# Splitting the first head pair in three pieces, and moving bias work from GpSimd to ScalarE, in a banded-attention and expert kernel

**Trace summary.** How to read it: one execution, slowest core, us unless ns; L and a number is a source line. 1 busy time by engine, 2 the same in 40 slices (tenths; PEclk the granted TensorE clock), 3 DMA queues, 4 the chain that set the end, 5 groups by cost and what they waited for, 6 DMA issues and landing times.

```text
span 642.1 us, 9533 instructions
## 1 busy us (share of the span) xinstructions
PE 591.2 (92%) x3238; PEld 519.6 (81%) x3239; DVE 270.3 (42%) x566; ACT 241.5 (38%) x401; POOL 126.7 (20%) x130
## 2 busy tenths in 40 slices
PE   2899998899999999999999999745999999999995
PEld 1899996599899989998998999634787887888884
DVE  5366666544422122212212111684837168456321
ACT  4688875332211111121101111504736277447121
POOL 7979840000000000000000000001421222122121
PEclk9799999999999999999999999955999999999999
DMA  7687621342201000100001030415957259470110
GB/s 274 261 277 297 236 80 55 123 153 98 66 33 50 1 1 0 51 1 0 1 1 49 4 128 0 163 58 181 324 216 262 81 161 361 135 268 29 49 43 26
DMA packets 24708, 73.79 MB, mean 115 GB/s; under 512 B 2863, under 2 KB 3391, under 8 KB 24672
## 3 DMA queue, kind: packets, MB, share of 16 engines
q1 hardware_dynamic: 21584, 65.37, 28.9%
q0 software_dynamic: 2672, 7.62, 3.5%
q10 hardware_dynamic: 416, 0.33, 0.2%
HBM read 67.02 MB, written 7.34 MB: 116 GB/s over the span
## 4 chain that ended last, share of the span: by engine, by line
PE 83%; DVE 7%; issue 4%; POOL 3%; ACT 1%; ACTq 1%; DMA 1%; DVEq 0%; POOLq 0%
PE bank L461 62%; PE bank L1214 4%; PE bank L1226 3%; PE bank L1248 3%; PE bank L1247 2%; DVE wbuf L609 2%; PE bank L935 2%; PE bank L505 2%; PE bank L524 1%; POOL bias L1463 1%; PE bank L533 1%; PE bank L908 1%; PE bank L874 1%; POOL k_parts L1456 1%; DMA xs<-mixed,take 1%
## 5 line engine op out<-in xcount | busy, mean ns | idle before, releaser
L461 PE MATMUL bank<-uT,wbuf 128*128 128x384 f32 x768 | 144.9, 337 | 1.4 <-DVE uT L694 1.4
L461 PE MATMUL bank<-wbuf,hid 128*128 128x512 f32 x576 | 145.1, 396 | 0.0
L461 PEld LDWEIGHTS bank<-uT,wbuf 128*128 128x128 f32 x768 | 136.2, 188 | 6.9 <-DVE uT L694 1.6
L729 DVE SCALAR_TENSOR_TENSOR hid<-bank,hid 128x384 fp32r<-128x384 f32 x64 | 35.7, 558 | 208.4 <-ACT hid L671 208.4
L461 PEld LDWEIGHTS bank<-wbuf,hid 128*128 128x128 f32 x576 | 106.0, 188 | 20.6 <-issue 0.8
L671 ACT ACTIVATE hid<-bank 128x384 fp32r<-128x384 f32 x64 | 31.5, 492 | 226.1 <-PE bank L461 226.1
L461 PE MATMUL bank<-wbuf,xT 128*128 128x512 f32 x360 | 90.9, 403 | 1.7 <-DVE xT L1024 1.7
L461 PE MATMUL bank<-wbuf,hT 128*128 128x512 f32 x360 | 89.8, 398 | 2.4 <-DVE hT L1042 2.2
L461 PEld LDWEIGHTS bank<-wbuf,xT 128*128 128x128 f32 x360 | 68.3, 193 | 15.9 <-issue 2.1
L461 PEld LDWEIGHTS bank<-wbuf,hT 128*128 128x128 f32 x360 | 65.3, 188 | 16.3 <-issue 2.2
L1066 POOL IOTA rev<- 128x96 f32 x1 | 0.3, 294 | 315.8 <-PE bank L461 315.8
(11 more groups left out here) (174 smaller groups left out, 632.8 us busy)
## 6 DMA issues: line engine op xcount, KB each, us to landing
raw<-in_w_dram SPq DMA_DIRECT2D x32, 512.0 KB, 4.6
late_raw<-in_w_dram SPq DMA_DIRECT2D x32, 512.0 KB, 4.7
raw<-in_w_ch_dram SPq DMA_DIRECT2D x16, 512.0 KB, 3.3
k_raw<-in_kT_dram SPq DMA_DIRECT2D x7, 960.0 KB, 4.9
vs<-in_vw_dram SPq DMA_DIRECT2D x8, 715.0 KB, 4.6
q_raw<-in_qT_dram SPq DMA_DIRECT2D x7, 768.0 KB, 7.3
mixed<-x SPq DMA_DIRECT2D x12, 256.0 KB, 2.1
k_raw<-in_kT_dram SPq DMA_DIRECT2D x1, 640.0 KB, 5.1
```

The source lines that it names most:

```text
L461: last = pe.matmul(dst, lhs[a], rhs[b_], start=start and i == 0, stop=stop and i == 2)
L729: dve.scalar_tensor_tensor(hid[i % 2][:, 1, :], bank[3 + i % 2][:, 0:BN], 0.0, hid[i % 2][:, 0, :].bitcast(F32), ALU.max, ALU.subtract).th ...
```

**Timings so far.**

- median of 3 runs: 643.66 us (642.03 to 645.25)
- profiled execution, its own time: 643.74 us
- its span: 642.1 us
- PE busy over the span: 591.2 us (92%)
- DVE / ACT / POOL busy: 270.3 / 241.5 / 126.7 us
- issues: `limits`, k's first piece (ACT's queue): 0.86, 1.30 us
- issues: q's first piece, the rest of k (SP's queue): 0.87, 1.61 us
- first scores matmul: 8.46 us
- first matmul after attention: 105.12 us

**Task.**

```python
rel = pos[:, None] - pos[None, :]
is_global = pos[None, :] < n_global                  # 8
is_local = (rel >= 0) & (rel < n_local)              # 96
dist = where(is_global & ~is_local, n_local, abs(rel))
scores = q @ k.T / sqrt(D) - slopes[h] * dist        # slopes = 2 ** -(h + 1)
x = softmax(where(is_global | is_local, scores, -1e9)) @ v
u = x + ((x.T @ U) @ V).T ;  m = u + relu(u @ w_ch1) @ w_ch2
out[s] = p[e] * relu(m[s] @ w1[e]) @ w2[e]           # one expert e of 8 per token
```

**Patch.** Pair 0 is cut in three pieces of 320 columns of k and 256 of q for each head, each with DMAs of its own. On ACT's queue k's first piece is issued ahead of `limits` (the two numbers n_global and n_local, from which DVE makes flags and distances). DVE makes the low parts of piece 0 before it finishes `dist`, and of piece 1 after it; POOL makes those of piece 2. The biases of heads 2 to 7 leave POOL for ACT: at t = 1 and t = 3 of pairs 0 to 2. POOL splits later pairs by thirds, and ACT casts their q by thirds, at t = 2, 3 and 4 of the pair before. PE waits for each piece at its own group.

```diff
-    FIRST = 2 * STEP
+    PIECE = 2 * STEP
+    PIECES = TB // 2
+    CAST_Q_AT, BIAS_AT = (2, 3, 4), (1, 3)
...
+        def pieces_up_to(n, c):
+
+            return 3 * (PIECES * (n - 1) + c + 1)
...
             sp.dma_start(q_raw[0][:, :, queries_of(0)], qT[0, :, :, queries_of(0)]).then_inc(qk_first, 16)
-            load_qk(0)
+            load_piece(1, qk_second)
+            load_piece(2, qk_in[0])
             load_v(0)
             load_qk(1)
...
                         if n == 0:
                             sp.wait_ge(lo_first, 4)
-                        late_enough(sp, parts, 3 * n)
+                            sp.wait_ge(lo_third, 2)
+                        late_enough(sp, parts, pieces_up_to(n, PIECES - 1))
                         load_qk(n + 2)
...
-                if t == 0:
-                    if n == 0:
-                        pe.wait_ge(lo_first, 2)
+                c, within = divmod(t, 2)
+                if within == 0:
+                    if n > 0:
+                        pe.wait_ge(parts, pieces_up_to(n, c))
+                    elif c < 2:
+                        pe.wait_ge(lo_first, 2 * (c + 1))
                     else:
-                        pe.wait_ge(parts, 3 * n)
-                if g == 2:
-                    pe.wait_ge(lo_first, 4)
+                        pe.wait_ge(lo_third, 2)
...
+            act.dma_start(k_raw[0][:, :, keys_of(0)], kT[0, :, :, keys_of(0)]).then_inc(qk_first, 16)
             act.dma_start(limits[:, :], limits_of).then_inc(limits_in, 16)
-            act.dma_start(k_raw[0][:, :, 0:FIRST], kT[0, :, :, 0:FIRST]).then_inc(qk_first, 16)
...
             with act.If(path(act)):
+                act.wait_ge(qk_second, 32)
+                split_piece(1)
                 act.wait_ge(dist_done, 1)
                 for h in range(2):
-                    act.activation(bias[:, h, :], dist[:, :], ACT.Copy, scale=slope(h)).then_inc(bias_first, 1)
+                    prepare_bias(h)
+                act.wait_ge(qk_in[0], 32)
+                split_piece(2)
                 for g in range(GROUPS + TURN_LAG):
                     if g >= TURN_LAG:
                         keep_turned(g - TURN_LAG)
                     if g < GROUPS:
                         exponentials(g)
-                        if g == 0:
-                            split_rest()
-                        if g % TB == 0 and g // TB + 1 < PAIRS:
-                            split_q(g // TB + 1)
+                        n, t = divmod(g, TB)
+                        if t in CAST_Q_AT and n + 1 < PAIRS:
+                            split_q(n + 1, CAST_Q_AT.index(t))
+                        if t in BIAS_AT and 2 * n + 2 < H:
+                            prepare_bias(2 * n + 2 + BIAS_AT.index(t))
...
             link(dve.scalar_tensor_tensor(reach, rel, nl, far, ALU.is_ge, ALU.max))
+            split_piece(0)
             link(dve.scalar_tensor_tensor(reach, reach, out_of_reach, rel, ALU.mult, ALU.add))
             dve.scalar_tensor_tensor(dist[:, :], key, nl, reach, ALU.max, ALU.min).then_inc(dist_done, 1)
...
             with dve.If(path(dve)):
+                split_piece(1)
                 for g in range(GROUPS + HALF + 2):
                     if g < GROUPS:
                         score(g)
-                        if g == 1:
-                            split_rest()
...
-                pool.tensor_copy(k_parts[:, par, 0, :, :], k_raw[par][:, :, :]).then_inc(parts, 1)
-                pool.wait_ge(parts, 3 * n - 2)
+                for c in range(PIECES):
+                    pool.tensor_copy(k_parts[:, par, 0, :, keys_of(c)], k_raw[par][:, :, keys_of(c)]).then_inc(parts, 1)
+                    pool.wait_ge(parts, pieces_up_to(n, c) - 2)
+                    low_part_of_k(par, c).then_inc(parts, 1)
+                    pool.wait_ge(q_hi, PIECES * (n - 1) + c + 1)
+                    low_part_of_q(par, c).then_inc(parts, 1)
...
             with pool.If(path(pool)):
-                for h in range(2, H):
-                    prepare_bias(h)
+                split_third()
                 for n in range(1, PAIRS):
                     split_qk(n)
```

More of the change, by code:

```diff
@@ L433, in full_pool @@
             pool.wait_ge(lo_first, 2)
+            pool.wait_ge(qk_second, 32)
             for i in range(2):
@@ L436, in full_pool @@
             pool.wait_ge(v_in[0], 16)
+            for h in range(H):
+                last = pool.memset(slopes[:, h:h + 1], slope(h))
+            last.then_inc(f_const, 1)
             pool.iota(f_rel[:, :], [[-1, S]], base=0, channel_multiplier=1,
@@ L1118, in load_qk, with load_piece @@
             def load_qk(n):
[L1119 to L1122, removed]
+                sp.dma_start(k_raw[n % 2][:, :, :], kT[n, :, :, :]).then_inc(qk_in[n % 2], 16)
+                sp.dma_start(q_raw[n % 2][:, :, :], qT[n, :, :, :]).then_inc(qk_in[n % 2], 16)
+            def load_piece(c, landed):
+                sp.dma_start(k_raw[0][:, :, keys_of(c)], kT[0, :, :, keys_of(c)]).then_inc(landed, 16)
+                sp.dma_start(q_raw[0][:, :, queries_of(c)], qT[0, :, :, queries_of(c)]).then_inc(landed, 16)
             def load_v(n):
@@ L1267, in _, with split_piece, split_q, prepare_bias @@
         def _(act):
+            act.dma_start(k_raw[0][:, :, keys_of(0)], kT[0, :, :, keys_of(0)]).then_inc(qk_first, 16)
             act.dma_start(limits[:, :], limits_of).then_inc(limits_in, 16)
-            act.dma_start(k_raw[0][:, :, 0:FIRST], kT[0, :, :, 0:FIRST]).then_inc(qk_first, 16)
             act.wait_ge(const_ready, 1)
             act.copy(inv[:, 0:2], ones[:, 0:2]).then_inc(table_in, 1)
+            def split_piece(c):
+                act.copy(q_parts[:, 0, :, queries_of(c)], q_raw[0][:, :, queries_of(c)]).then_inc(hi_first, 1)
+                act.copy(k_parts[:, 0, 0, :, keys_of(c)], k_raw[0][:, :, keys_of(c)]).then_inc(hi_first, 1)
             act.wait_ge(qk_first, 32)
[L1273 to L1281, removed]
+            split_piece(0)
+            def split_q(n, c):
                 act.wait_ge(qk_in[n % 2], 32 * (n // 2 + 1))
                 late_enough(act, qk_done, TB * (n - 1))
-                act.copy(q_parts[:, n % 2, :, :], q_raw[n % 2][:, :, :]).then_inc(q_hi, 1)
+                act.copy(q_parts[:, n % 2, :, queries_of(c)], q_raw[n % 2][:, :, queries_of(c)]).then_inc(q_hi, 1)
+            def prepare_bias(h):
+                act.activation(bias[:, h, :], dist[:, :], ACT.Copy, scale=slope(h)).then_inc(bias_ready, 1)
             def exponentials(g):
@@ L1351, in _, with split_piece @@
             link(dve.scalar_tensor_tensor(reach, rel, nl, far, ALU.is_ge, ALU.max))
+            def split_piece(c):
+                cut = q_parts[0:D, 0, :, queries_of(c)]
+                dve.wait_ge(hi_first, 2 * c + 1)
+                dve.tensor_tensor(cut, q_raw[0][0:D, :, queries_of(c)], cut.bitcast(F32), ALU.subtract).then_inc(lo_first, 1)
+                dve.wait_ge(hi_first, 2 * c + 2)
+                dve.tensor_tensor(k_parts[:, 0, 1, :, keys_of(c)], k_raw[0][:, :, keys_of(c)],
+                                  k_parts[:, 0, 0, :, keys_of(c)].bitcast(F32), ALU.subtract).then_inc(lo_first, 1)
+            split_piece(0)
             link(dve.scalar_tensor_tensor(reach, reach, out_of_reach, rel, ALU.mult, ALU.add))
             dve.scalar_tensor_tensor(dist[:, :], key, nl, reach, ALU.max, ALU.min).then_inc(dist_done, 1)
[L1354 to L1365, removed]
             def score(g):
@@ L1374, in score @@
                     head = 2 * n + h
[L1375 to L1378, removed]
+                    if t == 0 and head < H:
+                        dve.wait_ge(bias_ready, head + 1)
                     dve.tensor_tensor_reduce(TS[g % 3][:, h, 0:w], score_bank[2 * (g % 2) + h][:, 0:w],
@@ L1448, in _, with low_part_of_q, low_part_of_k, split_third @@
                                pattern=[[1, P]], channel_multiplier=-1).then_inc(const_ready, 1)
+            def low_part_of_q(par, c):
+                cut = q_parts[0:D, par, :, queries_of(c)]
+                return pool.tensor_tensor(cut, q_raw[par][0:D, :, queries_of(c)], cut.bitcast(F32), ALU.subtract)
+            def low_part_of_k(par, c):
+                return pool.tensor_tensor(k_parts[:, par, 1, :, keys_of(c)], k_raw[par][:, :, keys_of(c)],
+                                          k_parts[:, par, 0, :, keys_of(c)].bitcast(F32), ALU.subtract)
+            def split_third():
+                pool.wait_ge(hi_first, 5)
+                low_part_of_q(0, 2).then_inc(lo_third, 1)
+                pool.wait_ge(hi_first, 6)
+                low_part_of_k(0, 2).then_inc(lo_third, 1)
             def split_qk(n):
```

25 lines of the change are left out of this document (10 added, 15 removed).

**Effect.** The kernel now needs 0.61% less time.

The changed kernel ran at 639.73 us (median of 7 runs, 637.71 to 640.27) against 642.25 us for the kernel before in the same session (7 runs): a ratio of 0.9939, 95% interval 0.9919 to 0.9960. It is faster, by 0.6% where 1.3% was forecast (the medians alone lie 2.5 us apart, 0.4%), and 639.73 lies 0.2 us above the upper end of the predicted range, 632.5 to 639.5. The profiled execution took 640.27 us, with a span of 638.6 us against 642.1, so 3.5 us shorter where 8.3 were forecast.

What follows compares the result with a forecast made beforehand. PE was taken to bound settled attention, leaving two early stalls to win. Terms 2.5 (group 2 earlier) + 2.9 (group 6 wait) + 3.2 (slow clock) - 0.3 (ACT) = 8.3 us off 643.74 gave 635.4 us, range 632.5 to 639.5.

Steps and rivals of the forecast that it cites:

- both stalls: Start of attention: PE idles after groups 0 and 1 until 14.77, and after group 5 until 24.96.
- all behind attention moves as a whole: After attention: everything starts when PE, DVE and ACT are through, so the full 8.3 us lead carries over.
- one of the signs that the prediction named for being wrong: Behind attention: the prediction is wrong if something there takes back the lead; no size given.
- the second rival's: Group 6: pieces late, it still waits up to 1 us, clock may fall again; 637 to 639.5 us, chance 0.17.
- part one: Start up to group 2's scores: they come at 12.3 instead of 14.77, 2.5 us earlier.
- I take 4.9: ACT's queue at the start: assumed landing time of `limits` behind k's first piece, 4.9 us.
- part two: Stall before group 6: the 2.92 us wait goes, with a slack of 1.3 us.
- a third costs a third, and at most 0.1 us more: POOL's low parts and casts by thirds: at most 0.1 us more an instruction, 9.7 to 10.3 us per pair.
- the slack does not run out: POOL in later pairs: 9.7 to 10.3 us against PE's 10.19 keeps it ahead through seven pairs.
- a lower clock between 20 and 60 us: Attention: sign of a wrong prediction, PE's granted clock falling in that time; full clock was forecast.
- part four: ACT in pairs 0 to 2: added biases and casts cost 0.1 us a pair, 0.3 in all.
- at most one instruction of 0.8 us: DVE and POOL sharing a port around 11.6 us: at most one 0.8 us instruction held, inside 1.9 us slack.

Runs made afterwards that it cites:

- experiment 7: Changed kernel with only pair 1 split by thirds and pairs 2 to 7 split whole as before; 645.22 us, ratio 1.0032.
- experiment 2: Kernel before with one edit, k's first piece issued ahead of `limits` on ACT's queue; 646.16 us, ratio 1.0053.
- Experiment 6: Changed kernel with DVE instead of POOL making the low part of q's third piece of each later pair; 638.68 us, ratio 0.9915.
- experiment 8: Changed kernel with seven more 128x128 matmuls in PE's idle time at the end of attention; 638.44 us, ratio 0.9926.
- experiment 9: Changed kernel with seven extra 128x128 matmuls behind PE's wait for `attn_done`, at the head of the mixer; 641.86 us, ratio 0.9980.
- experiment 12: Changed kernel with `limits` ahead of k, q's last third low part on DVE, and seven matmuls in the end-of-attention gap; 635.67 us, ratio 0.9877.
- kernel 4: Changed kernel with DVE's low parts of piece 0 back behind the last two steps of `dist`; 639.37 us, ratio 0.9944.
- experiment 3: Kernel before with one edit, the biases of heads 2 to 7 moved from POOL to ACT; 642.29 us, ratio 0.9986.
- experiment 1: Changed kernel with `limits` again issued ahead of k's first piece on ACT's queue; 639.07 us, ratio 0.9945.
- experiment 11: Changed kernel with `limits` ahead of k's first piece and q's last third low part on DVE; 637.04 us, ratio 0.9897.
- Experiment 5: Kernel 4 with POOL's third piece made to wait until DVE's second piece is through; 638.39 us, ratio 0.9917.

**Why the prediction was right in direction and too large.**

Right were: both stalls as what could be won, the removal of the one before group 6 and of the slow clock behind it (5.20 us from group 6 to 9), and the length of DVE's chain (7.28 us from the first use of `limits` to group 2; 7.35 forecast). Wrong was that all behind attention moves as a whole: of a lead of 5.6 us there, 2.1 were lost again, which is one of the signs that the prediction named for being wrong. The time is nearest to the second rival's (637 to 639.5), but not by its mechanism: PE did not stop at group 6 and the clock did not fall between 20 and 60 us.

The span is 4.8 us longer than forecast. Term by term:

- **`limits` (part one), +1.4 at group 9.** The step "I take 4.9" failed: the landing was 6.57, beyond the upper bound of 5.1. That it would wait behind k was right, and so is what the ring order of the Trainium skill ("DMA: Bandwidth & Descriptors", "Queues, rings and completion order") would make of it; that a small DMA behind a large one lands with it was wrong. It landed 1.2 us after it. In the nine profiles with k ahead it landed 0.1 (experiment 7) to 1.8 us (experiment 2) after k, and was first used at 5.9 to 7.0; what sets this is open. Group 2 was 1.7 late, and 0.2 came back up to group 9.
- **POOL's thirds (part two), +1.5.** The step that failed is "a third costs a third, and at most 0.1 us more". A third costs 0.12 to 0.13 us more than a third of the whole: 715 against 598 ns, 1554 against 1433, 1281 against 1155. Nine of them make 1.1 us a pair, and 9.5 + 1.1 = 10.6. Even the 0.1 us that I allowed should have been summed as 0.9, not 0.8, and ends past the 10.19 of PE. The q and k rows (3464 and 4299 ns) already gave a constant of 0.12 us an instruction; I let the bias row of 818 ns, another form of instruction, talk me out of it. So "the slack does not run out" was wrong from pair 4 on. Experiment 6 shows the cost by its removal: the four slips (1.6 us) go, and attention ends 1.1 us earlier, since DVE's share of the work costs 0.4.
- **The clock at the end of attention, +1.4.** No term at all. I had listed a lower clock between 20 and 60 us as what would make the sum wrong, and not the 1.79 us of idle time at the end of attention, which stands in the trace of before and did no harm there. Experiments 8, 9 and 12 show that the idle time is what the fall goes with (it is not sufficient, as kernel 4 and the kernel before show); in experiments 2 and 3, with the slow clock gone at group 6, one appeared here. Why it does so in most runs and not in all stays open.
- **ACT's biases and casts (part four), -0.3.** They stopped PE nowhere: no wait of PE or of its weight loads for ACT's copies or exponentials appears up to 96 us. In experiments 1 and 11, where groups 4 and 5 come earlier, such waits of up to 0.37 us do.
- **Behind attention, +0.8.** The lead goes from 4.3 to 3.5 us between the mixer and the end, 0.4 of it up to the routing stage, at 436 us. I did not look for its cause.

The rule of the Trainium skill on the shared port ("SBUF — State Buffer", "SBUF: two separate sides") was used for the past stall only, and the claim of "at most one instruction of 0.8 us" held in the changed kernel by luck: POOL's first third ran 1.39 us instead of 1.28, beginning 0.25 us before DVE was through. In experiment 4 the trace agrees with the rule at full price, 2.6 us on DVE, although there it was DVE that waited through two of POOL's instructions. Experiment 5 shows the cause by keeping POOL out.

**What to carry to other kernels.**

A small DMA on which a chain of work depends goes ahead of the large ones of its queue, even of the one that seems to be wanted first; how much of that reaches the end depends on what bounds the stretch behind it (3.1 us at group 2 was 1.15 at the end of attention). Before work is cut in pieces on the engine that is nearly the bound, compare its cost with the constant of each instruction included, taken from two sizes of the same form, with the period of the engine that it feeds. And when a stall goes that lowered TensorE's clock, look at the next idle stretch behind it, since the fall may only move there; a few unused matmuls in the gap are worth a trial.

**What was not expected of the hardware.**

- A stop of PE of 1.4 or 1.8 us before group 6 was followed by no lower clock (experiments 3 and 2), stops of 2.7 us there and 4.3 before group 12 were (before, and experiment 7). At the end of attention, by the mean clock of the span, 1.79 us were followed by a fall in most runs of the changed kernel.
- Seven matmuls of 128x128 in that gap, 1.78 us of PE's time for nothing, made the kernel no slower and by its median 0.7 to 1.3 us faster (638.44 against 639.10 and 639.73; the intervals overlap), and 0.5% faster than the same matmuls after the gap, where the intervals do not overlap.
- A DMA of 2 KB took 5.0 us behind one of 320 KB, 1.2 us past the landing of that one (0.1 to 1.8 in nine profiles).
